# Reordering ScalarE and VectorE work around the matmuls, and one more wait on GpSimd

## What was changed

In the first layer VectorE's scaling of the probabilities becomes a function of its own. The first half of the transposes now follows the leaky maximum of the step, and the second half moves to the next step. GpSimd has one more wait before it makes a tile's combinations, for the count of turned probabilities. In the second layer ScalarE's `square(k)` and `magnitude(k + 1)` move ahead of the copy `keep_u2`, and `linear(k + 1)` follows that copy directly. No operation is added to or taken from an engine but the one wait.

```diff
--- before.py
+++ after.py
@@ -86,6 +86,7 @@
 AHEAD = 15
 SCORES_AT = {AHEAD: 0, 5: 1, 10: 2}
 TURN_AT = {f + 1: g for f, g in SCORES_AT.items()}
+TURN_REST_AT = {f + 2: g for f, g in SCORES_AT.items()}
 VALUES_AT = {4: 0, 9: 1, 14: 2}
 SAVE_AT = {5: 0, 10: 1, 14: 2}
 
@@ -643,6 +644,9 @@
             def parts_y(t):
                 b11, b12, b21, b22 = (y[:, 2 * k:2 * k + 2, HALF * n:HALF * (n + 1)] for k in (0, 1) for n in (0, 1))
                 pool.wait_ge(y_saved, KT * t + 2 * KT)
+                if t < TILES - 2:
+                    pool.wait_ge(probs_turned, GPT * (t + 2) - EARLY + 1)
                 part_y(t, 0, b11)
                 part_y(t, 1, b21)
                 part_y(t, 2, b22)
@@ -1149,17 +1153,17 @@
                     seed_u2(n)
                 if 0 <= k < UNITS_B:
                     root(k)
+                    square(k)
                 if ends:
                     save_out(m, 0)
+                if 0 <= k < UNITS_B:
+                    magnitude(k + 1)
                 if n < STEPS_B:
                     keep_u2(n)
                 if 0 <= k < UNITS_B:
-                    square(k)
+                    linear(k + 1)
                 if ends:
                     save_out(m, 1)
-                if 0 <= k < UNITS_B:
-                    magnitude(k + 1)
-                    linear(k + 1)
                 if n < STEPS_B:
                     keep_u3(n)
                 if ends:
@@ -1251,8 +1255,7 @@
                             at.loop_halves[CHUNK * q:CHUNK * (q + 1), :, h, :])
                 return last
 
-            def turn_probs(g, at):
-
+            def scale_probs(g, at):
                 dve.wait_ge(exp_ready, g + 1)
                 nc.vector.tensor_scalar(at.safe, at.loop_sums, SUM_EPS, None, ALU.add).then_inc(sums_ready, 2)
                 dve.wait_ge(sums_ready, 3 * g + 2)
@@ -1261,6 +1264,8 @@
                 nc.vector.tensor_tensor(at.loop_probs, at.loop_probs,
                                         at.loop_inv.unsqueeze(2).broadcast_to([P, SETS * CPG, KEYS]),
                                         ALU.mult).then_inc(normalised, 1)
+
+            def turn_probs(g, at):
                 dve.wait_ge(normalised, g + 1)
                 turn_blocks(at, (0, 1))
 
@@ -1349,12 +1354,14 @@
                 for f in range(LAG, NF + LAG if t < TILES - 1 else NF):
                     if attention(t, f, TURN_AT):
                         g, to, gi = attention(t, f, TURN_AT)
+                        scale_probs(g, loop_att[gi])
+                    leak(n0 + f, f % NF)
+                    if attention(t, f, TURN_AT):
                         turn_probs(g, loop_att[gi])
-                        leak(n0 + f, f % NF)
+                    if attention(t, f, TURN_REST_AT):
+                        g, to, gi = attention(t, f, TURN_REST_AT)
                         turn_probs_rest(loop_att[gi])
-                        leak_low(n0 + f, f % NF)
-                    else:
-                        step_a(n0 + f, f % NF)
+                    leak_low(n0 + f, f % NF)
                     if early(t, f, EARLY_SCORES) is not None:
                         g = early(t, f, EARLY_SCORES)
                         shift_scores(g, g % GPT, 1, 1, loop_att[g % GPT])
```

## The program it belongs to

```python
# attention: 32 queries of a chunk see 8 memory keys and up to 56 keys around the chunk
a = exp(scores - max); a = a / (sum(a) + 1e-9); out = a @ v_full
# first layer
h = x @ w_in; g = maximum(0.01 * h, h); y = g @ w_out
# second layer, with its own weights
h = y @ w2_in
P = a0 + a1*h + a2*h**2 + a3*h**3
Q = 1 + abs(b0)*abs(h) + abs(b1)*h**2
out = (P / (Q + 1e-6)) @ w2_out
```

## Baseline

| What | Value |
| --- | --- |
| Time, median of 3 runs | 1138.49 us (1136.77 to 1143.67) |
| The profiled execution, its own time | 1138.75 us |
| Its span in the profile | 1137.0 us |
| PE busy | 1110.5 us (98%) |
| PEld busy | 1026.7 us (90%) |
| DVE busy | 789.8 us (69%) |
| ACT busy | 632.4 us (56%) |
| POOL busy | 308.2 us (27%) |
| First layer's matmuls of `gemm1`, first to last start | 25.9 to 597.7 us |
| Second layer's products, first to last start | 598.4 to 1114.9 us |
| Clock granted to TensorE, mean of the run | 0.998 of full |

### Profiler output for the unedited kernel

The page is one execution under the profiler, slowest core; times in us unless marked ns, Lnnn a source line. Parts: engine busy times, 40 slices in busy tenths (PEclk is TensorE's granted clock), DMA queues, the critical chain, the costliest instruction groups (busy, mean ns, idle before and its releaser), DMA issues.

```text
span 1137.0 us, 24186 instructions
## 1 busy us (share of the span) xinstructions
PE 1110.5 (98%) x9363; PEld 1026.7 (90%) x9363; DVE 789.8 (69%) x1354; ACT 632.4 (56%) x1377; POOL 308.2 (27%) x338
## 2 busy tenths in 40 slices
PE   7999999999999999999999999999999999999997
PEld 6999999999999999999999888888888888888886
DVE  5655565655556756555225988888889889898896
ACT  3323333333333333323326788878887888878875
POOL 3991843716537256350500001011100000000000
PEclk9999999999999999999999999999999999999999
DMA  7662474644745535450397454445445335335333
GB/s 264 208 200 75 149 242 136 206 152 118 258 132 200 187 97 187 159 153 1 84 394 269 184 174 170 155 145 193 144 149 213 130 120 203 125 114 199 130 105 101
DMA packets 113138, 188.30 MB, mean 166 GB/s; under 512 B 23552, under 2 KB 54400, under 8 KB 112000
## 3 DMA queue, kind: packets, MB, share of 16 engines
q1 hardware_dynamic: 113024, 186.75, 48.6%
HBM read 135.33 MB, written 51.38 MB: 164 GB/s over the span
## 4 chain that ended last, share of the span: by engine, by line
PE 84%; DVE 7%; ACT 5%; issue 3%; DMA 1%; SPq 0%; ACTq 0%; DVEq 0%
PE psum L846 7%; PE psum L813 7%; PE psum L814 7%; PE psum L787 7%; PE psum L815 7%; PE psum L769 7%; PE psum L771 7%; PE psum L770 7%; PE psum L848 7%; PE psum L847 7%; PE psum L788 6%; PE psum L789 6%; ACT probs L989 1%; PE psum L731 1%; DMA grp<-groups_in 1%
## 5 line engine op out<-in xcount | busy, mean ns | idle before, releaser
L846 PE MATMUL psum<-x,w 128*128 128x256 f32 x672 | 194.1, 289 | 5.7 <-DVE psum L1425 5.6
L848 PE MATMUL psum<-x,w 128*128 128x256 f32 x672 | 189.7, 282 | 0.0
L847 PE MATMUL psum<-x,w 128*128 128x256 f32 x672 | 189.6, 282 | 0.0
L769 PE MATMUL psum<-x_hi,w 128*128 128x384 f32 x504 | 169.2, 336 | 8.1 <-DVE leaky L1336 8.0
L787 PE MATMUL psum<-g_hi,w 128*128 128x384 f32 x508 | 174.5, 344 | 0.0
L788 PE MATMUL psum<-g_lo,w 128*128 128x384 f32 x508 | 169.8, 334 | 0.0
L789 PE MATMUL psum<-g_hi,w 128*128 128x384 f32 x508 | 169.8, 334 | 0.0
L771 PE MATMUL psum<-x_hi,w 128*128 128x384 f32 x504 | 168.6, 334 | 0.0
L770 PE MATMUL psum<-x_lo,w 128*128 128x384 f32 x504 | 168.4, 334 | 0.0
L1336 DVE TENSOR_TENSOR leaky<-psum,scaled 128x384 f32<-128x384 f32 x128 | 71.1, 555 | 137.2 <-ACT scaled L1019 133.9
L1025 ACT CAST g_hi<-leaky 128x384 fp32r<-128x384 f32 x127 | 65.4, 515 | 166.1 <-DVE leaky L1336 166.1
(11 more groups left out here) (130 smaller groups left out, 2308.8 us busy)
## 6 DMA issues: line engine op xcount, KB each, us to landing
w<-w_out_scratch SPq DMA_DIRECT2D x192, 256.0 KB, 3.0
x<-x_in_scratch SPq DMA_DIRECT2D x42, 512.0 KB, 6.0
grp<-groups_in SPq DMA_DIRECT2D x23, 768.0 KB, 5.1
raw<-weights_in SPq DMA_DIRECT2D x64, 256.0 KB, 3.0
w<-w_in_scratch SPq DMA_DIRECT2D x8, 1792.0 KB, 14.4
grp<-groups_in SPq DMA_DIRECT2D x23, 512.0 KB, 5.5
x_in_scratch<-y_parts SPq DMA_DIRECT2D x28, 384.0 KB, 3.4
x_in_scratch<-y_parts SPq DMA_DIRECT2D x28, 256.0 KB, 2.7
```

The costliest lines, as they stand in the source:

```text
L769: nc.tensor.matmul(bank, hi, x_hi[b][:, k, :], start=(k == 0), stop=False)
L846: nc.tensor.matmul(to, hi, high, start=(i == P1 and k == 0), stop=False, skip_group_check=True)
L847: nc.tensor.matmul(to, hi, low, start=False, stop=False, skip_group_check=True)
L848: last = nc.tensor.matmul(to, lo, high, start=False, stop=(k == 1), skip_group_check=True)
```

## On the chip

Faster: a run takes 1.2% less time than it did.

The changed kernel takes 1125.13 us (median of 4 runs, 1124.08 to 1128.23). The ratio to the kernel before is 0.9875, with a 95% interval of 0.9838 to 0.9913, so it is 1.25% faster, about 14 us. The ratio compares the mean of its runs with the mean of the runs of the kernel before (median 1139.45 us with one more run than the 3 of the first table). The profiled execution took 1124.08 us, with a span of 1122.3 us.

The account below looks back on a forecast made before the run. TensorE, busy 98% of the span, was taken to bound both phases. 1138.5 - 8 (first layer) - 9 (second layer) = 1121.5 us, with 0.5 us allowed for imperfect recovery: 1122 us, range 1115 to 1131.

Parts of the forecast that it names:

- The larger of its two terms: Second layer, ScalarE's order: magnitude and linear term come about 0.9 us earlier per step, winning most of about 9 us.
- the other term: First layer, VectorE's order: the leaky maximum ahead of the transposes ends TensorE's 8 waits, a gain of about 8 us.
- The rival in the prediction: Second layer: u2 copy behind square and magnitude delays P7, 0.5 us a step, +24 us, about 1154 us; chance of slower 0.04.

Follow-up runs that it names:

- the GpSimd wait that bites: The kernel before with one GpSimd wait, a group later than the changed kernel's, so it is really waited for: 1159.11 us, ratio 1.0165.

## Looking back

### Why the prediction was right on the time, and where its sum was off

**The main cause of the gain** is VectorE's order in the first layer. Put into the kernel before alone, it took 1127.1 us (ratio 0.9903) and shortened the first layer's stretch of matmuls from 571.8 to 561.9 us. TensorE had waited eight times, 8.0 us in all, for the leaky maximum; in seven of the eight, four transposes (1.78 us) stood ahead of it in VectorE's queue. With the maximum first, 0.2 us are left: the eighth wait, at the start of the layer, which has no transposes ahead of it. The prediction counted 8 us for this and got 10.2, because a visible wait costs more than the idle time it shows: in the kernel before, the matmul before one wait and the one behind it start 1.63 us apart where 0.17 is usual, and the row shows 1.29 us of idle time. Over the eight places matmuls started 10.0 us late in all. Putting the four transposes back ahead of the maximum brought 7.9 us of waits and 1135 us back.

**The GpSimd wait costs and brings nothing**, as the prediction said. Taken out of the changed kernel, it left 1125.7 us against 1125.1. The count it asks for is reached in step 17 of a tile, and the wait for y just ahead of it ends only after step 18.

**The second layer was mis-sized.** There VectorE makes c22, a sum that TensorE's product P4 waits for. The prediction put the loss behind c22 at about 9 us (0.2 us in each of 46 steps) and said that bringing ScalarE's linear term forward wins most of it. Both halves failed.

The loss was larger. With c22 moved ahead of the low part in VectorE's queue and ScalarE's order as before, layer 2 took 502.0 us where the kernel before took 516.5: 14.5 us. The 0.2 us were read from one step. They hold for the ordinary steps, but in six steps, in which ScalarE also copies finished blocks out of their banks, TensorE waited up to 1.0 us for c22, 5.6 us in all, and its matmuls started 7.2 us late in these six; the sum left them out.

The change recovered only 2.7 us of it (3.1 with ScalarE's order alone). The failed step is the inference from "VectorE waits 54.7 us for the linear term, and then makes c22" to "c22 comes that much earlier". Between the two stands VectorE's low part of the unit before (a value less its rounding), which needs ScalarE's rounding, and the rounding stands in ScalarE's queue behind the copy of u3, a partial sum, which needs TensorE's product P7. With the linear term early, ScalarE waited 43.7 us for P7, and VectorE waited 57.1 us for the rounding where it had waited 10.0. In the ordinary steps c22 did not move at all (3.11 us after the first matmul of P7, before and after). In the six others the wait for it fell from 0.92 to 0.42 us (5.6 us in all before, 2.6 after), and that is the gain. Rounding ahead of the cubic term, which takes the cubic term out of the chain from P7 to c22 and leaves VectorE's order alone, brought the full 12 us from the changed kernel (501.9 us). With c22 first the old order of ScalarE was as fast as the new one (1113.7 against 1112.6 us).

**So the sum was right partly by luck**, because two errors pulled against each other. The prediction was 1122 us from -8 and -9; the profile has -10.2 and -2.7, plus 1.6 us at the start of the kernel that no edit touches. The larger of its two terms came out at less than a third. The time stayed inside the range of 1115 to 1131 us because the other term was too small by 2 us and the start was shorter by chance; the range would have held even without any gain in the second layer.

**The rival in the prediction**, that the copy of u2 comes late for product P7, did not happen in the changed kernel: a weight load waits for that copy once, 0.3 us. The price was real, though. Moving that copy behind one more ScalarE entry of 0.82 us, in the kernel with c22 first, cost 9.7 us of layer 2 and took the time to 1125.6 us. That is 0.2 us a step. With c22 first the copy had ended 0.7 us before P7's first matmul and 0.45 us before its weight load.

**The better kernel** is the changed one with c22 ahead of the low part: 1112.6 us, 2.3% below the kernel before. Of the waits of its layer-2 products only two remain, 0.4 and 0.3 us, and rounding before the cubic term on top of it brought nothing (1115.4 us, layer 2 again 501.8).

Left open: how much of the first-layer stalls GpSimd's company causes. GpSimd was at work beside VectorE in all seven stalls behind transposes. A GpSimd wait of one group more, in the kernel before, halved the waits (4.2 us), but also delayed loads.

### What to carry to other kernels

When a wait on a slower engine is removed, read the queue entries between it and the instruction that TensorE needs, and ask of each what releases it; here the first one that depended on TensorE's own product fixed the time, and the rest only exchanged waits. Before multiplying the loss of one step by the number of steps, look for steps that differ: the longest wait for c22 (1.5 us) was three times the mean (0.5 us), and six such steps made half of the loss and all of the gain. The cheapest repair is often to move the needed instruction itself ahead of entries that nobody is waiting for: one swap of two queue entries gave 12.5 us here where bringing the linear term forward gave 3. Keep a wait on a helper engine free, or check which DMA issues stand behind that helper's stores.

### What the runs showed of the hardware

- TensorE's busy share does not tell how much is left. It is 99% in the changed kernel (span 1122.3 us) and 99% with c22 first (1110.2 us). The Trainium skill says of this, in "Perfetto Trace Analysis", section "Identifying the Most-Contended Engine", that the matmul busy share is not a good measure of how close a kernel is to its bound; these two profiles agree. The weight loads' busy share, 92% and 93%, moved little too. Weight loads that wait (19.3 us in 46 waits) and matmuls of 0.39 us instead of 0.28 were the signs.
- An idle stretch of TensorE cost more than itself. With the GpSimd wait that bites, TensorE waited 5.27 us for a group. The stretches around it (us, then busy us of PE, PEld, DVE, ACT, POOL, then the granted clock, the DMA share and GB/s):

```profile
163.00:169.00 6.00, 0.73 (x5) 0.41 (x3) 1.73 (x1) 0.00 (x0) 5.66 (x7) 0.83 1.00 302
169.00:172.00 3.00, 3.00 (x69) 2.40 (x70) 0.65 (x2) 1.00 (x2) 0.41 (x1) 0.50 1.00 389
172.00:176.00 4.00, 4.00 (x19) 4.00 (x19) 2.30 (x3) 1.62 (x11) 3.19 (x4) 0.78 0.61 174
```

  After the idle stretch the granted clock was 0.50, the lower of the two levels (1.2 GHz), and matmuls of 384 columns took 0.52 us, 0.32 apart, where 0.33 and 0.17 are usual; it was back at 1.00 by 176 us. Three of the four waits for a group, of 4.9 to 5.8 us, were followed by such a stretch; behind the fourth, of 1.7 us, the clock stayed at 1.00. The first layer grew by 20.9 us although these waits came to 17.7 us and those for the maximum fell by 3.8; the slow stretches account for 5.4 us of the 7.0 left.
- VectorE's operations on two SBUF operands were up to 2.7 times as long beside GpSimd: the low part of a slice of the first layer took 1.50 us at most and 0.56 at least, the low part of x and the quadratic 1.50 against 0.68. Its transposes (0.42 to 0.44 us) and the maximum, which reads one operand from PSUM (0.54 to 0.56 us), did not change. A small addition of a constant to one SBUF operand (128x8) took 0.17 us, and up to 0.78 beside GpSimd, so two operands are not the only case. The Trainium skill, "SBUF — State Buffer", section "SBUF: two separate sides", has a port pair that a VectorE operation with two SBUF inputs and a GpSimd operation that reads SBUF hold one at a time; the durations of the two-operand operations agree with it.
